# The first pair of MLP tiles of each batch taken as a plain product, in an attention, Fourier, MLP and gated-mixing kernel

## The diff under test

Pairs 0 and 8 take their product plainly: eight block products, 48 matmuls, in four quarters, from four token quarters and four weight quarters without sums. Their token sums T1 to T4 are made on VectorE while that product runs, for the pairs behind. The token quarter B12 is now kept too, and T4 takes its place in the buffer later. The order of the second matrix's quarters is now C11, C21, C12, C22. The weights of pairs 0 and 1 are loaded in the attention's last heads; those of pair 0, both matrices, and the sums and upper halves of pair 1 are made there. The first batch's normalisation is done in two halves of three token tiles, and the second batch's statistics move from pair 0 to pair 1. Six of the 12 groups of mixing weights are transposed and split behind the first six, in the first batch's mixing.

```diff
 
         C11, C21, C12, C22 = range(4)
 
-        LATER = (C12, C11, C21, C22)
-        LAST = (C11, C21, C12, C22)
-
-        B11, B21, B22, T1, T2, T3, T4 = range(7)
-
-        UN_ORDER = ((B11, B21, B22, T1, T2, T3, T4), (B11, B21, T2, T3, T1, T4, B22))
+        B11, B21, B22, T1, T2, T4, T3, B12 = range(8)
+        UN_ORDER = (B11, B21, B12, B22, T2, T3, T1, T4)
+        TOKEN_SUMS = (T1, T2, T3, T4)
+
+        def plain(n):
+
+            return n % PAIRS == 0
+
+        def split_pairs(n):
+
+            return n - (n > 0) - (n > PAIRS)
+
+        def product_at(n, step):
+            return 4 * n + 3 * split_pairs(n) + step
+
+        def part_at(n, i):
+            return 4 * split_pairs(n) + i
 
...
+        A11, A12, A22, A21 = 4, 5, 6, 0
+
+        SPLIT_PARTS = (slice(0, 4), slice(4, 6), slice(6, 7))
+        PLAIN_PARTS = (slice(4, 6), slice(0, 1), slice(6, 7))
+
+        def w1_parts(n):
+            return PLAIN_PARTS if plain(n) else SPLIT_PARTS
+
+        def w1_source(n, i):
+
+            quarters = [M1["W1R"][:, n % 2, f, :, :].rearrange("p (c k) j -> p c k j", c=2) for f in range(2)]
+            if plain(n):
+                return (quarters[0], quarters[1][:, 0:1], quarters[1][:, 1:2])[i]
+            return (M1["W1S"][:, :, :, :], quarters[0], quarters[1][:, 1:2])[i]
 
...
+                if not t.looped and t.head(0) == HEADS - 3:
+                    load_w1(0)
+                    load_w2(0)
+                    load_w1(1)
...
+                if not t.looped and t.head(0) == HEADS - 2:
+                    weight_sums(1)
+                    first_weights_lower()
+                    w2_lower(0)
...
-            def token_sums(b):
-
-                pool.wait_ge(t12_done, 2 * b + 1)
-                pool.tensor_tensor(un_source(T3), un_quarter(1, 1), un_quarter(1, 0), ALU.subtract).then_inc(t34_done, 1)
-                pool.wait_ge(t12_done, 2 * b + 2)
-                pool.tensor_tensor(un_source(T4), un_quarter(0, 1), un_source(T2), ALU.subtract).then_inc(t34_done, 1)
...
-            weight_sums(0)
-            first_weights_lower()
-            reciprocal_deviation(0)
-            token_sums(0)
+            for block in range(2):
+                reciprocal_deviation(0, block)
             for n in range(NP):
-                if n == PAIRS - 1:
-                    token_sums(1)
-                if n + 1 < NP:
+                if n and n + 1 < NP and not plain(n + 1):
                     weight_sums(n + 1)
-                w2_lower(n)
-                last_quarter(n)
-                if n == 0:
-                    reciprocal_deviation(1)
+                if n == 1:
+                    for block in range(2):
+                        reciprocal_deviation(1, block)
+                if n:
+                    w2_lower(n)
+                if not plain(n):
+                    last_quarter(n)
...
+                    if b and j == T - 1:
+                        pe.wait_ge(glo_done, 2 * 7 + 2)
+                        un_transposes(3, 7)
+                        for n in range(4, T):
+                            pe.wait_ge(ut_done, n - 3)
+                            un_transposes(n, n)
...
+            def plain_product(n, quarter):
+
+                b, s = n // PAIRS, n % 2
+                bank = (CHAIN_BANK, SIDE_BANK)[quarter % 2]
+                if quarter == C11:
+                    pe.wait_ge(w1_lo, 3 * n + 3)
+                    if n:
+                        pe.wait_ge(hlo_done, 4 * (n - 1) + 3)
+                    else:
+                        pe.wait_ge(x_upd, NT - 3)
+                elif quarter == C21:
+                    if n:
+                        pe.wait_ge(pre_done, 2 * split_pairs(n))
+                    else:
+                        pe.wait_ge(x_upd, NT - 2)
+                else:
+                    pe.wait_ge(hlo_done, 4 * n + quarter - 1)
+                parts = (((A11, B11), (A12, B21)), ((A21, B11), (A22, B21)), ((A11, B12), (A12, B22)), ((A21, B12), (A22, B22)))[quarter]
+                for w, k in parts:
+                    pe.wait_ge(utl_done, 8 * b + UN_ORDER.index(k) + 1)
+                    for kk in range(KH):
+                        last = mm3(PS[:, bank, 0:HALF], M1["W1H"][:, s, w, kk, :], M1["W1L"][:, s, w, kk, :],
+                                   un_upper(k)[:, kk, :], un_lower(k)[:, kk, :], (w, k) == parts[0] and kk == 0,
+                                   (w, k) == parts[1] and kk == KH - 1)
                 last.then_inc(p_rdy, 1)
 
             def second(n, quarter):
@@ -1171,32 +1219,37 @@
...
             def pair(n):
-                later = [lambda quarter=quarter: second(n - 1, quarter) for quarter in LATER] if n else [lambda: None] * 4
+                if plain(n):
+                    for quarter in range(4):
+                        plain_product(n, quarter)
+                        if n:
+                            second(n - 1, quarter)
+                    return
                 product(n, P1)
                 product(n, P2)
-                later[0]()
+                second(n - 1, C11)
                 product(n, P6)
                 product(n, P7)
-                later[1]()
+                second(n - 1, C21)
                 product(n, P5)
                 product(n, P4)
-                later[2]()
+                second(n - 1, C12)
                 product(n, P3)
-                if 1 <= n <= T:
-                    pe.wait_ge(pre_done, 2 * n + 2)
+                if n <= T:
+                    pe.wait_ge(pre_done, 2 * split_pairs(n) + 2)
                     un_transposes(T + n - 1, SIDE_BANK)
-                later[3]()
+                second(n - 1, C22)
 
             def token_weights(n):
...
-                        token_weights(2 * j - 1)
                     first(b, j)
                     if b == 0:
-                        token_weights(2 * j)
-                if b == 0:
-                    token_weights(2 * T - 1)
-                pe.wait_ge(sgl_done, 2 * T)
+                        token_weights(j)
                 pe.wait_ge(g_done, b * (2 * T) + 2 * T - 2)
-                for tiles in (range(TH), range(TH, TH + 1), range(TH + 1, TH + 2), range(TH + 2, T)):
+                for n, tiles in enumerate((range(TH), range(TH, TH + 1), range(TH + 1, TH + 2), range(TH + 2, T))):
                     for j in range(TH):
+                        if n == 0 and j == 0:
+                            pe.wait_ge(sgl_done, T)
                         mix(b, j, tiles)
+                        if b == 0 and (n == 0 or n == 2):
+                            token_weights(T + TH * (n // 2) + j)
                 gated_transposes(b, 0)
                 for j in range(TH, T):
                     if j >= 4:
                         pe.wait_ge(gate_done, b * T + j - 3)
+                    pe.wait_ge(sgl_done, T + TH + j - TH + 1)
                     mix(b, j, range(T))
...
+                if not t.looped and t.head(0) == HEADS - 2:
+                    weights_hi(0)
                 if t.has(3):
                     low_rows(t, 3, 0)
                 if t.has(0):
                     exponentials(t, 5)
+                if not t.looped and t.head(0) == HEADS - 2:
+                    w2_upper(0)
+                if not t.looped and t.head(0) == HEADS - 1:
+                    weights_hi(1)
                 if not t.looped and t.head(0) == HEADS:
...
             for n in range(NP):
+                if plain(n):
+                    hidden_hi(n, C11)
+                    if n:
+                        weights_hi(n + 1)
+                        w2_upper(n)
+                    hidden_hi(n, C21)
+                    hidden_hi(n, C12)
+                    un_hi(n // PAIRS, 4)
+                    hidden_hi(n, C22)
+                    un_hi(n // PAIRS, 5)
+                    continue
                 keep_part(n, P1, 0)
+                if plain(n - 1):
+                    un_hi(n // PAIRS, 6)
+                hidden_hi(n, C11)
+                keep_part(n, P6, 1)
+                if plain(n - 1):
+                    un_hi(n // PAIRS, 7)
                 next_un(n, 0, P1)
+                keep_part(n, P7, 2)
                 next_un(n, 1, P2)
-                keep_part(n, P6, 1)
-                next_un(n, 2, P6)
-                keep_part(n, P7, 2)
                 if n + 1 < NP:
                     weights_hi(n + 1)
-                next_un(n, 3, P7)
-                hidden_hi(n, C11)
                 keep_part(n, P5, 3)
                 w2_upper(n)
-                next_un(n, 4, P5)
+                next_un(n, 2, P4)
                 hidden_hi(n, C21)
-                next_un(n, 5, P4)
                 hidden_hi(n, C12)
-                if 1 <= n <= T:
+                if n <= T:
                     un_copy(T + n - 1, SIDE_BANK)
-                next_un(n, 6, P3)
+                next_un(n, 3, P3)
                 hidden_hi(n, C22)
                 if PAIRS + 3 <= n < PAIRS + 7:
```

(184 more changed lines are left out.)

141 lines of the change are left out of this document (60 added, 81 removed).

## The program it belongs to

```python
attn  = masked_softmax(q @ k.T * scale) @ v        # mask: equal 6-bit hash of q and k; 2 x 8 heads, 768 x 64
x     = heads_side_by_side(attn)                   # (2, 768, 512)
u     = x + real(fft2(x))                          # over tokens and features
un    = (u - mean(u)) / sqrt(var(u) + 1e-6)
x     = u + relu(un @ w_ch1) @ w_ch2               # w_ch1: 512 x 2048
h     = gelu(x @ w_in); g, v = halves(h)           # w_in: 512 x 1024
vn    = layer_norm(v) * g_ln
out   = x + (g * (w_sg @ vn + b_sg)) @ w_out       # w_sg: 768 x 768 (the mixing weights)
```

## The kernel as it stood

| | before |
|---|---|
| median of 3 runs | 760.35 us |
| the profiled execution's own time | 761.2 us |
| its span | 759.1 us |
| TensorE busy | 724.8 us, 95% |
| VectorE busy | 461.1 us, 61% |
| ScalarE busy | 383.6 us, 51% |
| GpSimd busy | 364.0 us, 48% |
| mean granted TensorE clock | 0.977 |

### Its profile

How to read it: one execution, slowest core, us unless ns; L and a number is a source line. 1 busy time by engine, 2 the same in 40 slices (tenths; PEclk the granted TensorE clock), 3 DMA queues, 4 the chain that set the end, 5 groups by cost and what they waited for, 6 DMA issues and landing times.

```text
span 759.1 us, 11754 instructions
## 1 busy us (share of the span) xinstructions
PE 724.8 (95%) x3893; PEld 598.4 (79%) x3893; DVE 461.1 (61%) x707; ACT 383.6 (51%) x714; POOL 364.0 (48%) x343
## 2 busy tenths in 40 slices
PE   9999999999999979779999979999999998999998
PEld 8866667666667979679999958999998886888886
DVE  6978787787776799764333664343323683238732
ACT  4778877887874443444444543544542462025400
POOL 4278788788884450544543563346642334003300
PEclk9999999999999999789999989999999998999999
DMA  4323233232311321012221133322003000010001
GB/s 96 74 62 81 58 74 72 64 73 64 72 32 65 119 84 56 1 56 80 78 65 57 56 114 108 112 71 88 37 2 139 1 1 0 28 56 1 0 15 69
DMA packets 71076, 45.18 MB, mean 60 GB/s; under 512 B 44997, under 2 KB 61561, under 8 KB 70521
## 3 DMA queue, kind: packets, MB, share of 16 engines
q1 hardware_dynamic: 70456, 41.19, 19.7%
q0 software_dynamic: 576, 3.43, 1.3%
HBM read 35.42 MB, written 3.15 MB: 51 GB/s over the span
## 4 chain that ended last, share of the span: by engine, by line
PE 87%; DVE 8%; ACT 2%; issue 1%; DMA 1%; SPq 0%; POOL 0%; POOLq 0%; DVEq 0%; ACTq 0%
PE PS L780 83%; DVE mneg L1684 1%; PE PS L804 1%; DVE BL L1935 1%; PE PS L1254 1%; PE PS L1208 1%; DMA ops<-mrow 1%; PE PS L919 1%; DVE hL L1967 1%; PE PS L1199 0%; DVE X L1885 0%; DVE X L1974 0%; DVE Y L1859 0%; ACT unT L1305 0%; DVE ops L1655 0%
## 5 line engine op out<-in xcount | busy, mean ns | idle before, releaser
L780 PE MATMUL PS<-ops 98*128 98x384 f32 (+1 forms) x576 | 134.8, 359 | 3.2 <-DMA ops<-mrow 1.3
L780 PEld LDWEIGHTS PS<-ops 98*128 98x128 f32 (+1 forms) x576 | 95.2, 189 | 43.9 <-ACT E L1321 19.1
L1684 DVE TENSOR_REDUCE mneg<-PS 128x1 f32<-128x768 f32 x96 | 91.5, 956 | 37.0 <-PE PS L780 36.3
L1321 ACT ACTIVATE E<-PS 128x384 f32<-128x384 f32 x192 | 83.5, 486 | 46.4 <-PE PS L780 45.6
L601 POOL TENSOR_TENSOR esum<-esum,E 128x768 f32<-128x768 f32 x56 | 102.4, 1829 | 2.9 <-ACT E L1321 0.3
L696 POOL TENSOR_TENSOR W2L<-W2R,W2H 128x1024 fp32r<-128x1024 f32 x16 | 38.5, 2409 | 120.6 <-ACT W2H L1305 75.5
L780 PE MATMUL PS<-BH,W1H 128*128 128x384 f32 x224 | 78.4, 350 | 15.0 <-DVE BL L1935 5.6
L780 PE MATMUL PS<-W2H,hH 128*128 128x512 f32 x192 | 76.6, 399 | 1.4 <-DVE X L1974 1.4
L780 PE MATMUL PS<-BH,W1L 128*128 128x384 f32 x224 | 77.9, 348 | 0.0
L780 PE MATMUL PS<-BL,W1H 128*128 128x384 f32 x224 | 77.1, 344 | 0.0
L780 PE MATMUL PS<-W2L,hH 128*128 128x512 f32 x192 | 76.1, 397 | 0.0
(11 more groups left out here) (213 smaller groups left out, 1628.8 us busy)
## 6 DMA issues: line engine op xcount, KB each, us to landing
W1R<-in_moe_w_ch_dram SPq DMA_DIRECT2D x32, 256.0 KB, 3.1
W2R<-in_moe_w_ch_dram SPq DMA_DIRECT2D x32, 256.0 KB, 2.9
ops<-ops SPq DMA_DIRECT2D x30, 192.0 KB, 3.0
qk<-in_k_dram SPq DMA_DIRECT2D x32, 96.0 KB, 2.5
qk<-in_q_dram SPq DMA_DIRECT2D x32, 96.0 KB, 2.5
vn<-in_v_dram SPq DMA_DIRECT2D x32, 96.0 KB, 2.5
out_dram<-X SPq DMA_DIRECT2D x12, 256.0 KB, 2.0
WsgR<-in_moe_w_sg_dram SPq DMA_DIRECT2D x1, 2304.0 KB, 8.9
```

What stands on the lines that cost most here:

```text
L780: return pe.matmul(dst, lhs, rhs, start=start, stop=stop, **kw)
L1321: act.activation(A["E"][:, e_slot(t, 0, kt), half(a)], PS[:, ST_BANK + a, 0:HALF], ACT.Exp, scale=EXP_SCALE).then_inc(exp_done, 1)
L1684: dve.tensor_reduce(A["mneg"][:, s, j:j + 1], PS[:, bank:bank + 2, 0:HALF], AX.XY, ALU.max, negate=True).then_inc(max_done, 1)
```

## On the chip

Change in run time: -1.4%.

The changed kernel takes 748.93 us (median of 4 runs, 748.47 to 750.69) where the kernel before takes 760.34: a ratio of 0.9861, 95% interval 0.9837 to 0.9886, 11.4 us less. The profiled execution took 748.48 us, its span is 746.7, the mean granted TensorE clock 0.991 (0.977 before). In the changed kernel line 803 is the helper that issues nearly every matmul, line 1358 the one for ScalarE's copies.

A forecast was written before the change was run, and what follows sets the result against it. TensorE, busy for 95% of the span, was taken to bound the kernel. Gains of 11.4 + 4.7 + 0.5 less 2.5 gave 14.1 us, so 746 us; a little more slow clock going made 744.5, range 738 to 751.

The forecast's parts named there:

- Main cause: First batch's pair 0: taken plainly it needs no token sum; 12.7 us there is waiting and slow clock.
- First batch's size: Pairs 0 and 1: 12.7 plus 2.9 us regained, less 1.2 for six more matmuls and 3 of waiting; about 11.4 us.
- Given back: Second batch's statistics moved into pair 1 cost about 2 us, splitting weights in the last heads 0.5; 2.5 in the sum.
- early splits: Attention's last heads: splitting weights while they run loads GpSimd and ScalarE, counted as 0.5 us lost.
- The way to end slower: Early splits on GpSimd hold up the last heads, transform starts late, pair 1 starves at low clock: 764 us; slower 0.03.
- Second batch: Two TensorE waits and pair 8's slow matmuls, 6.9 us, less 1.2 for the plain product and about 1; gain 4.7 us.
- Mixing: Ahead of the 54 mixing matmuls: one of two WsgL leaves the chain, transposes only move; gain 0.5 us.

## Review

### Why the prediction was right, and where its steps missed

The forecast was 744.5 us with a range of 738 to 751; 748.93 was measured. Direction and range held. The gain was 11.4 us, where 15.8 had been forecast. That the time stayed in the range was in part luck: a gain in the Fourier transform that had no term made up for losses that were put too low. With the weight work that brought this gain moved back, the kernel took 752.02 us, outside the range.

**Main cause: right.** The step was that the first batch's pair 0 would no longer wait for token sums once it was taken plainly. In the kernel before TensorE waited five times, 9.6 us in all, between the transform's end and the start of pair 1:

```profile
309.59 0.41 PE L780 MATMUL PS<-BH,W1H 128*128 128x384 f32 x1 [1.72 <-DVE BL L1935]
...
312.10 0.66 PE L780 MATMUL PS<-BH,W1H 128*128 128x384 f32 x1 [1.23 <-DVE BL L1935]
...
316.99 0.66 PE L780 MATMUL PS<-BH,W1H 128*128 128x384 f32 x1 [2.63 <-DVE BL L1935]
...
324.54 0.45 PE L780 MATMUL PS<-BH,W1H 128*128 128x384 f32 x1 [1.00 <-ACT part L1305]
...
328.88 0.66 PE L780 MATMUL PS<-BH,W1H 128*128 128x384 f32 x1 [3.02 <-DVE hL L1967]
```

In the changed kernel it waits once, 1.17 us. With pair 0 alone taken by seven products again, and the work on weights unchanged, the kernel took 757.68 us: 7.6 to 8.75 of the 11.4 us are gone, as one goes by the ratios to the kernel before or by the medians. The time from the transform's end to the start of pair 1 is 21.0 us before, 18.4 with the seven products, 9.5 in the changed kernel. Between the last two lie 8.9 us: 6.9 of waits (6.15 and 1.88 against 1.17) and 3.1 of lower clock (granted 0.57 from 310 to 320 us), less 1.05 for the six matmuls more. Up to 3.7 us of the wait of 6.15 belong to the order on ScalarE, where the copy that frees a PSUM bank comes behind five copies of token operands. The plain product needs neither the sums nor that copy, and no run parts the two.

**First batch's size: right in sum, wrong in parts.** It was put at 11.4 us: 12.7 of waiting and slow clock in pair 0, 2.9 of slow clock in pair 1, less 1.2 for the six matmuls and 3 for new waits. The trace shows 11.5 for pair 0 alone. Its waiting and slow clock were 13.7, since its matmuls over 384 tokens take 0.174 us each at the full clock and not the 0.20 of a whole pair's mean; the six more cost 1.05, and the one new wait 1.17. The 2.9 us of clock did come back (granted 0.84 and 0.75 from 320 to 340 us before, 1.00 from 304 to 331 after), but pair 1 spent them on the statistics.

**Transform: missed.** No term stood for it, and it gained 3.4 us in the profiled execution. Some 1.5 us of that are a full clock in 72 of its matmuls (8.92 us) that three other profiled executions with the same instructions there did not have (10.44 or 10.45). The weight work moved into the last heads had been weighed only as a load there. Where it left, VectorE got faster: with that work put back, five VectorE instructions on the path (one fold, two Z, two Y, the additions that prepare the transform's operands) took 6.52 us instead of 3.81, TensorE started on the 72 matmuls 2.0 us later, and the kernel took 752.02 us, 3.1 more. A fold or Y instruction reads two tiles in SBUF, and while GpSimd ran beside it one took 3.15 us where it takes 0.95 alone. The Trainium skill ("GPSIMD Engine Reference", § 1 Specifications) says that GpSimd's SBUF interfaces are shared with VectorE, with contention for VectorE instructions that read two SBUF inputs or run in a two-port mode. The trace agrees: in the changed kernel VectorE's instruction for hL from two SBUF tiles takes 547 to 2140 ns, hL with its source in PSUM never over 558.

**Given back: right in kind, too small.** The step said that the statistics moved into pair 1 cost about 2 us, and the early splits 0.5, 2.5 in all. With the statistics shortened to 8 columns the kernel took 744.89 us, so they cost 4.0: in the trace a wait of 3.22 us ahead of the transposes, and 0.95 us of lower clock in the 63 matmuls behind it (13.38 us, not 12.43). The 2 us had been given without a working, and the wait alone is more. The early splits cost more than 0.5 as well: with ScalarE's upper halves for pair 1 and GpSimd's share moved back, the transform's first fold started 1.7 us earlier; that loss is contained in the 3.4 us net gain of the transform. The way to end slower that the forecast named, early splits that hold up the last heads, lies close by: with four more weight sums made there and pair 0 by seven products, the transform ended 14.8 us later and the kernel took 770.20 us. And another loss had no term: the normalisation of a token tile in pairs 2 to 6 now starts together with GpSimd's subtraction for W2L and takes 2.68 us instead of 0.54. With W2L cut to 8 columns in these pairs the kernel took 746.92 us, 2.0 less; with the normalisation put ahead of the addition before it, 747.17. These two make about 6 us, where 2.5 had been allowed for everything.

**Second batch: too large.** 4.7 us had been forecast, with about 1 us of new waits. The waits of 2.76 and 2.59 us of the kernel before are gone, but a new one of 4.30 us stands in pair 9, where 1.43 stood before: TensorE waits for six additions to X, and VectorE does the last three behind a token sum and a split that take 1.49 and 1.47 us beside GpSimd's weight sums, not 0.95. Its row in TensorE's timeline, and the windows around it:

```profile
456.86 0.47 PE L803 MATMUL PS<-W2H,hH 128*128 128x512 f32 x1 [4.30 <-DVE X L2056]
```

```profile
449.00:457.00 8.00, 3.50 (x18) 2.75 (x17) 7.37 (x10) 2.34 (x4) 4.74 (x4) 1.00 0.00 0
457.00:470.00 13.00, 13.00 (x58) 11.52 (x59) 7.14 (x9) 5.87 (x10) 2.54 (x2) 0.87 0.38 134
```

The clock falls to 0.87 behind that wait and takes 1.6 us, so the stage gained 2.1 net. This was read from the traces alone; no run isolates it.

**Mixing: right at the wait, wrong in sum.** The wait ahead of the mixing was to lose one of two subtractions, 0.5 us, and the transposes of mixing weights were only to move. From the last matmul ahead of it to the first behind it there are 4.6 us where there were 5.05. But the six groups of transposes took 1.8 us out of the stage ahead and 2.35 us in the mixing, the first of them 0.64 at the lower clock behind the wait, and from the first transposes of x to those of the gated tiles the kernel takes 0.2 us longer.

### What to carry to other kernels

A scheme that saves one product in eight is worth dropping for the one turn whose operands are not ready: here 1 us more of matmuls bought 8 to 9, against seven products whose bank copy stood late in ScalarE's order. When an instruction moves, read what the other engine runs at its new time, not only what it waits for; GpSimd beside VectorE made single instructions up to five times as long, and the change moved some work out of such a meeting and some into one. A wait of a few microseconds on TensorE should be priced with the clock behind it.

### What was not expected of the hardware

- A VectorE tensor_scalar from SBUF to SBUF that starts with a GpSimd instruction ends 0.28 us behind it: 2.68 against 2.40 us, five times alike. Alone it takes 0.54. It also took 0.54 when GpSimd's instruction was cut to 0.22 us and the next one, of 1.22 us, started 0.18 us after it. Instructions with two SBUF inputs are stretched less regularly, those over 768 columns from 0.95 to between 1.4 and 3.15 us.
- TensorE's clock can stay at its lower level for over 25 us of nearly unbroken work: 0.50 from 249 to 280 us in the run with added weight sums, after a wait of 2.44 us, with TensorE recorded as busy for 30.4 of the 31 us. Behind the longer wait of 4.30 us in pair 9 the mean over the next 13 us was 0.87. Why the clock stayed low so long in the first case was not looked into.
- The same 72 matmuls of the transform took 8.92 us in the changed kernel's profiled execution (granted clock 1.00) and 10.44, 10.44 and 10.45 in three others with the same instructions ahead of them (0.66 in the first 5 us of the last). The changed kernel's four times, spread over 2.2 us, go with their mean granted clocks: 748.47 and 748.48 us at 0.991, 749.39 at 0.989, 750.69 at 0.986. That these matmuls make the difference is not shown.
